# Block loads shared between two DMA queues, and the early loads of a spectral mixer reordered

## What was changed

Four things change. `load_blocks` on SyncE issues only block columns 0 and 2 of each half, and a new `load_blocks` on ScalarE issues columns 1 and 3, for the second block's operand ("x") at place 1 and for the first block's ("u") at place 8. In batch 0 the weights of items 5 to 13 follow directly on those of items 0 to 4, with the last filter loads one by one behind them, the loads of U, the turned matrix and the copies inside, and V behind all of them; ScalarE rounds V in the loop of row sums instead of the loop of frequencies. The last weight matrix of the second block is split in step 1 (places 4 to 7) instead of step 0 (places 12 to 15), and TensorE waits for it in two parts. The load of chunk 2, whose buffer holds that matrix until it is split, moves with it.

```diff
--- before.py
+++ after.py
@@ -469,17 +469,18 @@
                     load_f(1, n)
                 load_w(3)
                 load_w(4)
+                for i in range(A_W, PAIRS):
+                    load_w(i)
+                    if i < A_W + 4:
+                        load_f(2, i - A_W)
+                    if i == 9:
+                        sp.dma_start(w_turned, dft_4_turned).then_inc(u_loaded, 16)
+                        sp.dma_start(u_raw, U.rearrange("(p m) r -> p (m r)", m=H)).then_inc(u_loaded, 16)
+                    if i == 11:
+                        load_raw(1)
+                        sp.dma_start(copies[:], copies_in).then_inc(const_loaded, 16)
                 for k in range(4):
                     sp.dma_start(v_raw[k * RANK:(k + 1) * RANK], V).then_inc(v_loaded, 16)
-                for n in range(4):
-                    load_f(2, n)
-                sp.dma_start(w_turned, dft_4_turned).then_inc(u_loaded, 16)
-                sp.dma_start(u_raw, U.rearrange("(p m) r -> p (m r)", m=H)).then_inc(u_loaded, 16)
-                sp.dma_start(copies[:], copies_in).then_inc(const_loaded, 16)
-                for i in range(A_W, PAIRS):
-                    load_w(i)
-                    if i == 11:
-                        load_raw(1)
                 load_raw(0)
                 sp.dma_start(gains[:], gain.rearrange("(k p) -> p k", p=128), allow_slow_non_contiguous=True).then_inc(gains_loaded, 16)
                 sp.wait_ge(x_summed, PAIRS)
@@ -558,7 +559,7 @@
                 sp.wait_ge(turn_stored[x], 16 * (stored_earlier(x, c) + 1))
                 wait(sp, blocks_taken, KB * n)
                 for k in range(KB):
-                    for a in range(4):
+                    for a in range(0, 4, 2):
                         column = 128 * k + 32 * a
                         sp.dma_start(blocks[32 * a:32 * a + 32, k, 0:w].rearrange("r (b c) -> r b c", c=32),
                                      turn_scr[x][0:w, column:column + 32].rearrange("(b r) c -> r b c", r=32)).then_inc(blocks_loaded, 16)
@@ -582,14 +583,14 @@
                     if t == 0 and p == 10:
                         load_late(1)
                     c = t + 1
-                    if mixed_early(c + 1) and p == 8:
-                        load_tokens(c + 1)
-                    if mixed_late(c) and p == 7:
+                    if mixed_late(c) and p == (8 if c == 2 else 7):
                         if c == 2:
                             sp.wait_ge(late_split, 2 * M)
                         else:
                             all_out_stored(use(0, c // PER_BATCH + 1, 0))
                         load_tokens(c)
+                    if mixed_early(c + 1) and p == 8:
+                        load_tokens(c + 1)
                     if t and p == 1 and by_memory("x", t - 1):
                         load_blocks("x", t - 1)
                     if mixed_early(c) and p == 2:
@@ -638,14 +639,14 @@
                             first = 4 * (2 * (i - 3) + u)
                             done = act.activation(turned[:, :, first:first + 4, :], c_bank(i - 3, u).rearrange("d (k c m) -> d k c m", k=KB, c=4), ACT.Copy)
                         done.then_inc(c_copied, 1)
-                    if 8 <= i < 9 + PER_BATCH:
-                        round_v(i - 8)
                 act.wait_ge(c_copied, PAIRS)
                 for i in range(2):
                     round_c(i)
                 for i in range(PAIRS):
                     if i + 2 < PAIRS:
                         round_c(i + 2)
+                    if 3 <= i < 4 + PER_BATCH:
+                        round_v(i - 3)
                     wait(act, a_out_stored[i % A_OUT], 16 * (i // A_OUT))
                     act.wait_ge(rows_summed, i + 1)
                     act.activation(a_out[i % A_OUT], bank[i % 2][:P, :], ACT.Copy).then_inc(rows_copied, 1)
@@ -748,6 +749,17 @@
                     act.wait_ge(filled, e + 1)
                     act.activation(turned_hi[:, k, 0:w], ring[e % 4][:, 0:w], ACT.Copy).then_inc(hi_done, 1)
 
+            def load_blocks(x, c):
+
+                n, w = TURN[x, c], tiles(c) * 128
+                act.wait_ge(turn_stored[x], 16 * (stored_earlier(x, c) + 1))
+                wait(act, blocks_taken, KB * n)
+                for k in range(KB):
+                    for a in range(1, 4, 2):
+                        column = 128 * k + 32 * a
+                        act.dma_start(blocks[32 * a:32 * a + 32, k, 0:w].rearrange("r (b c) -> r b c", c=32),
+                                      turn_scr[x][0:w, column:column + 32].rearrange("(b r) c -> r b c", r=32)).then_inc(blocks_loaded, 16)
+
             def round_hidden(x, c, m):
                 e, w = ENTRY[x, c, m], tiles(c) * 128
                 act.wait_ge(filled, e + 1)
@@ -765,6 +777,8 @@
                     if t < CHUNKS:
                         round_hidden("a", t, 2 * p)
                         round_hidden("a", t, 2 * p + 1)
+                    if t and p == 1 and by_memory("x", t - 1):
+                        load_blocks("x", t - 1)
                     transform(g + p)
                 for i in range(4):
                     if t and i == 2:
@@ -773,6 +787,8 @@
                     transform(g + 4 + i)
                 for p in range(4):
                     sums_out(g + 8 + p)
+                    if mixed_early(t + 1) and p == 0:
+                        load_blocks("u", t + 1)
                     if t:
                         round_hidden("b", t - 1, 2 * p)
                         round_hidden("b", t - 1, 2 * p + 1)
@@ -1055,9 +1071,9 @@
                         rest_of_turned("x", t - 1)
                     if t < CHUNKS and i % 2 and i < tiles(t):
                         take_first(t, i // 2)
-                    if t == 0:
-                        split_late(0, 2 * i)
-                        split_late(0, 2 * i + 1)
+                    if t < 2:
+                        split_late(t, 2 * i)
+                        split_late(t, 2 * i + 1)
                     transform(g + 4 + i)
                 for p in range(4):
                     if t:
@@ -1075,9 +1091,6 @@
                         take("b", t - 1, i // 2)
                     if t < CHUNKS and i == 2:
                         normalise(t)
-                    if t == 0:
-                        split_late(1, 2 * i)
-                        split_late(1, 2 * i + 1)
                     transform(g + 12 + i)
 
         @block.tensor
@@ -1308,7 +1321,7 @@
                         second("a", t, i)
                     transform(g + 4 + i)
                 if t == 1:
-                    pe.wait_ge(late_split, 2 * M)
+                    pe.wait_ge(late_split, M)
                 for p in range(4):
                     if t:
                         first("b", t - 1, 2 * p)
@@ -1321,6 +1334,8 @@
                 if t + 1 < CHUNKS and not by_memory("u", t + 1):
                     pe.wait_ge(pair_taken, SUM["mix", t + 1, tiles(t + 1) // 2 - 1] + 1)
                     turn("u", t + 1, tokens[(t + 1) % 4])
+                if t == 1:
+                    pe.wait_ge(late_split, 2 * M)
                 for i in range(4):
                     if t and i < tiles(t - 1):
                         second("b", t - 1, i)
```

## The program it belongs to

```python
def reference(x, filt_r, filt_i, U, V, w1_a, w2_a, g_ln, w1_b, w2_b):   # x: 4 x 3136 x 256, f32
    y = irfft(rfft(x, axis=1) * (filt_r + 1j * filt_i), n=3136, axis=1)
    h = y.transpose(0, 2, 1) @ U @ V                     # rank 32 over the sequence
    u = y + h.transpose(0, 2, 1)
    a = u + relu(u @ w1_a) @ w2_a                        # 256 -> 1024 -> 256
    n = (a - mean(a)) / sqrt(var(a) + 1e-6) * g_ln
    return a + relu(n @ w1_b) @ w2_b                     # 256 -> 1024 -> 256
```

## The kernel as it stood

| | before |
|---|---|
| median of 3 runs | 1416.26 us |
| profiled execution: its time, its span | 1415.73 us, 1413.9 us |
| TensorE busy | 1357.6 us (96%) |
| VectorE, ScalarE, GpSimd busy | 816.2, 529.6, 348.9 us |
| TensorE busy, stretch 0 to 30, 30 to 60, 60 to 90 us | 23.36, 15.27, 25.35 us |
| TensorE busy, stretch 90 to 150 us | 55.23 us |
| TensorE busy, stretch 150 to 200 us | 36.42 us, granted clock 0.86 |
| TensorE busy, stretch 200 to 300 us | 99.62 us |
| TensorE busy, stretch 400 to 600, 1200 to 1414 us | 198.60, 205.80 us |
| DMA traffic | 167.72 MB, mean 119 GB/s |

### Profiler output for the unedited kernel

The page is one execution under the profiler, slowest core; times in us unless marked ns, Lnnn a source line. Parts: engine busy times, 40 slices in busy tenths (PEclk is TensorE's granted clock), DMA queues, the critical chain, the costliest instruction groups (busy, mean ns, idle before and its releaser), DMA issues.

```text
span 1413.9 us, 22191 instructions
## 1 busy us (share of the span) xinstructions
PE 1357.6 (96%) x8676; PEld 1213.1 (86%) x8676; DVE 816.2 (58%) x1493; ACT 529.6 (37%) x957; POOL 348.9 (25%) x280
## 2 busy tenths in 40 slices
PE   7688699999999999999999999999999999999998
PEld 6576599899888888988888898998888989899887
DVE  4674777764444568764534578775445555555443
ACT  3354344433444344343434334344423232222222
POOL 3242155522212154532212145441200000000000
PEclk9799899999999999999999999999999999999999
DMA  8647455554345375455355364554332133221200
GB/s 210 149 138 226 130 144 160 138 123 138 103 141 156 95 185 140 120 135 150 88 153 151 102 175 127 147 136 139 101 101 75 34 72 90 75 56 42 60 16 23
DMA packets 277715, 167.72 MB, mean 119 GB/s; under 512 B 189920, under 2 KB 246244, under 8 KB 277372
## 3 DMA queue, kind: packets, MB, share of 16 engines
q1 hardware_dynamic: 256780, 137.40, 37.7%
q10 hardware_dynamic: 20832, 28.91, 6.6%
HBM read 99.01 MB, written 67.24 MB: 118 GB/s over the span
## 4 chain that ended last, share of the span: by engine, by line
PE 88%; DVE 7%; issue 2%; DMA 2%; ACT 0%; SPq 0%; POOL 0%; DVEq 0%; POOLq 0%; ACTq 0%
PE all_bank L104 15%; PE all_bank L105 15%; PE all_bank L106 15%; PE all_bank L1263 12%; PE all_bank L1265 12%; PE all_bank L1264 12%; PE all_bank L1176 1%; PE all_bank L1175 1%; PE all_bank L1105 1%; PE all_bank L1279 1%; DVE all_bank L973 1%; DMA all_in<-in_x 1%; DVE all_chunks L997 1%; DMA pre_in<-in_x 1%; DVE all_turned_lo L984 1%
## 5 line engine op out<-in xcount | busy, mean ns | idle before, releaser
L1263 PE MATMUL all_bank<-all_w_parts,all_hidden_hi 128*128 128x256 f32 x1568 | 441.4, 282 | 0.0
L1264 PE MATMUL all_bank<-all_w_parts,all_hidden_lo 128*128 128x256 f32 x1568 | 440.3, 281 | 0.0
L1265 PE MATMUL all_bank<-all_w_parts,all_hidden_hi 128*128 128x256 f32 x1568 | 440.3, 281 | 0.0
L990 DVE SCALAR_TENSOR_TENSOR all_hidden_lo<-all_bank,all_hidden_hi 128x512 fp32r<-128x512 f32 (+1 forms) x400 | 269.8, 680 | 287.5 <-ACT all_hidden_hi L754 286.9
L754 ACT ACTIVATE all_hidden_hi<-all_bank 128x512 fp32r<-128x512 f32 (+1 forms) x400 | 236.0, 590 | 442.7 <-PE all_bank L106 438.8
L104 PE MATMUL all_bank<-all_turned_lo,all_w_parts 128*128 128x512 f32 (+1 forms) x800 | 314.9, 394 | 17.1 <-DVE all_turned_lo L984 15.6
L105 PE MATMUL all_bank<-all_turned_hi,all_w_parts 128*128 128x512 f32 (+1 forms) x800 | 313.5, 392 | 0.0
L106 PE MATMUL all_bank<-all_turned_hi,all_w_parts 128*128 128x512 f32 (+1 forms) x800 | 313.3, 392 | 0.0
L1263 PEld LDWEIGHTS all_bank<-all_w_parts,all_hidden_hi 128*128 128x128 f32 x1568 | 295.3, 188 | 2.9 <-issue 0.7
L1264 PEld LDWEIGHTS all_bank<-all_w_parts,all_hidden_lo 128*128 128x128 f32 x1568 | 295.6, 189 | 2.0
L1265 PEld LDWEIGHTS all_bank<-all_w_parts,all_hidden_hi 128*128 128x128 f32 x1568 | 295.4, 188 | 0.0
(11 more groups left out here) (118 smaller groups left out, 1416.3 us busy)
## 6 DMA issues: line engine op xcount, KB each, us to landing
all_chunks<-tokens_scr SPq DMA_DIRECT2D x24, 512.0 KB, 5.3
out_y<-all_chunks SPq DMA_DIRECT2D x24, 512.0 KB, 3.1
x_scr<-all_xn SPq DMA_DIRECT2D x23, 512.0 KB, 2.9
all_blocks<-x_scr SPq DMA_DIRECT2D x184, 64.0 KB, 2.7
u_scr<-all_chunks SPq DMA_DIRECT2D x19, 512.0 KB, 3.7
all_blocks<-u_scr SPq DMA_DIRECT2D x152, 64.0 KB, 2.8
all_in<-a_scr SPq DMA_DIRECT2D x42, 224.0 KB, 3.6
c_scr<-all_out ACTq DMA_DIRECT2D x42, 224.0 KB, 3.0
```

The lines of the kernel that those rows point to most:

```text
L990: dve.scalar_tensor_tensor(hidden_lo[:, m, 0:w], ring[e % 4][:, 0:w], 0.0, hidden_hi[:, m, 0:w].bitcast(F32), ALU.max, ALU.subtract).then_ ...
L1263: pe.matmul(to, hidden_hi[:, m, token], lo, start=m == 0, stop=False)
L1264: pe.matmul(to, hidden_lo[:, m, token], hi, start=False, stop=False)
L1265: done = pe.matmul(to, hidden_hi[:, m, token], hi, start=False, stop=m == M - 1)
```

## On the chip

Change in run time: -0.78%.

The changed kernel takes 1404.76 us (median of 4 runs, 1404.54 to 1405.16) against 1415.8 us before (4 runs in the same session): 11.0 us less, ratio 0.9922, 95% interval 0.9905 to 0.994. The profiled execution's span fell from 1413.9 to 1402.7 us.

A forecast was written before the change was run, and what follows sets the result against it. TensorE was taken to set the time almost everywhere, with openings in two waits near the start. Terms -10 + 2 - 7 + 2 + 1 = -12 us gave 1404.3 us, 1403.5 with the clock staying up; range 1393 to 1412.

The forecast's parts named there:

- Batch 0 gives back some 10 us: Batch 0, near the start: with weights in item order, some 10 us of VectorE's 11.7 us wait come back.
- Rounding V in the loop of row sums costs 2 us: Loop of row sums: seven more ScalarE operations of about 0.6 us in a nearly full loop, charged 2 us.
- The late split gives 7 us at the end of step 0 and costs 2 us in step 1: Splitting the last matrix later frees VectorE, 7 us back; sixteen operations in step 1 delay chunk 2's load, 2 us lost.
- a clock that stays up: End of step 0: without the second wait the clock stays up, taking the forecast from 1404.3 to 1403.5 us.
- The block loads cost 1 us in all steps: ScalarE takes four block loads, some 2 us twice a step; it should hardly block, so 1 us for all steps.
- Strongest way to slower: ScalarE's issues delay rounding past TensorE's slack, 1 us twice in each of 20 steps, +40 us: 1443 us; slower given 0.08.

## Looking back

### Why the prediction was right in the sum and wrong in two of its terms

The prediction was 1403.5 us in the range 1393 to 1412; measured were 1404.76 us. The outcome has one main cause: in batch 0 the weights of each item no longer stand behind loads that are needed later. With that reorder alone, nothing else changed but the place where V is rounded, the kernel took 1403.63 us (ratio 0.9925, interval 0.9909 to 0.9941), as much as the whole change gives (0.9922). The other two parts, each alone, gave 1.0033 (splitting the last weights a step later) and 1.0012 (half of the block loads on ScalarE).

- *Batch 0 gives back some 10 us.* Right in mechanism, too small. Item 5's weights were issued at 35.84 us behind V and the last filters, and VectorE stood 11.7 us. The stage became 13.1 us shorter (49.9 to 36.8 us from the first multiplication to the last), because a smaller wait of 1.4 us went with it and VectorE then ran 14 items with no gap, 2.83 us each. Nothing was lost to the transfers: in the stretch 30 to 60 us they rose from 152 to 204 GB/s. Moving V alone back leaves a wait of 4.1 us at item 5, moving all but V one of 4.5 us: both V and the filters with U mattered, by their bytes ahead in the same queue. That SyncE's issuing was itself held up explains little of it. In the three kernels with V alone, all but V or all of these loads moved back, item 5's weights go out 5.5 us after the first multiplication; before, it was 7.4 us, so the hold put them off by 2.0 us.
- *Rounding V in the loop of row sums costs 2 us.* About right. The loop of 14 row sums takes 21.5 us between its first and last copy instead of 20.3, with the seven V operations between them, in the kernel with the reorder alone. From batch 0's last multiplication to step 0's first matmul, the five kernels that round V there take 43.5 to 44.9 us and the three that don't 41.5 to 42.8, 2.0 us on average. In the same five, TensorE's granted clock is 0.85 to 0.91 in the first 20 us of step 0, in the three others 1.00. With the reorder alone this costs next to nothing (104.3 us from step 0's first matmul to chunk 0's store, 104.2 before), as TensorE still waits 8.6 us for VectorE at the end of step 0.
- *The late split gives 7 us at the end of step 0 and costs 2 us in step 1.* This step failed, in its sign. Alone it costs 3 us between step 0's first matmul and chunk 0's store (107.2 us against 104.2), and 0.33% in the timed runs. Reorder and late split together, without ScalarE's block loads, show it again: 107.7 us against 104.3 with the reorder alone. The 7 us did appear where they were forecast: VectorE made the turned operand 7.2 us earlier. The forecast took the wait that ended last for the only one. Behind it stood a second chain that nothing in the change shortens: the last column store, SyncE's wait for it (5.9 us), the loads of the first frequency item, their rounding on ScalarE and GpSimd. TensorE arrived earlier and waited 4.8 us there. The sixteen split operations then stood between VectorE's other work in step 1, and TensorE waited 2.9 us for a multiplication behind them. All waits together were as long as before (13.3 against 13.6 us), in two separate places, and the granted clock fell in both (0.65 and 0.88): TensorE was busy 3.6 us longer for the same matmuls. Nor did the 0.8 us come that the forecast added for a clock that stays up: in the changed kernel TensorE is busy 92.3 us from step 0's first matmul to chunk 0's store, 89.0 before.
- *The block loads cost 1 us in all steps.* Right within the changed kernel: from chunk 0's store to the end it takes 1189.3 us, and 1188.3 with all block loads back on SyncE. Added alone, ScalarE's issues cost 1.4 us from chunk 0's store to chunk 11's and 2.6 us to the end. The forecast had not seen step 0, where ScalarE reaches place 8 of its own program late: its half of the blocks was issued at 137.73 us, SyncE's at 122.62 us, and VectorE waited 6.3 us for it. Taking ScalarE's half away again removed that wait and gained nothing (1404.43 us): TensorE then waited 3.1 us for the first frequency item, and its granted clock was lower.
- *Strongest way to slower: ScalarE's issues delay its rounding past TensorE's slack in each step, 1443 us.* It happened once, in step 0. There ScalarE issues its four blocks ahead of the rounding of a column item (changed kernel, ScalarE, 125 to 150 us):

```profile
137.73 2.12 ACTq L760 DMA_DIRECT2D all_blocks<-u_scr  x4
139.95 0.63 ACT L722 ACTIVATE all_part_hi<-all_in 112x512 fp32r<-112x512 f32 x1 [2.60 <-issue]
```

  Before, the same rounding stood 0.44 us idle and not 2.60, and TensorE's wait for that item was 2.47 us and not 4.63. In the steps of the stretch 400 to 600 us it did not happen: with ScalarE issuing four loads in 2.76 us, TensorE is busy 198.4 us there, against 198.6 before.

So the sum came out in part by luck: batch 0 gave 3 us more than its term, while the late split gave none of its 5. What stays open is the size of the late split's loss within the changed kernel: between step 0's first matmul and chunk 0's store it shows 105.9 us, against 104.3 with the reorder alone, each from one trace, and the timed runs (1404.76 and 1403.63 us) don't tell the two apart.

The Trainium skill bears on the block loads. Its page "DMA: Bandwidth & Descriptors", section "Issuing engines are not separate DMA queues", says that transfers started by different engines end on the same 16 DMA engines, and that a second issuer saves only the time of issuing. The runs agree: half of the block loads on ScalarE's queue, alone, gave a ratio of 1.0012, and in the changed kernel no half of them lands sooner. From issue to landing the second block's 64 KB loads take 3.0 us (median) from SyncE and 4.0 us from ScalarE, against 2.7 us before.

### What to carry to other kernels

Order the loads of one queue by when they are needed, and count the bytes ahead of the load that the pacing engine waits for; a large load that is needed last costs about its transfer time if it stands early (8.6 us of batch 0 for V's 1.57 MB). Before charging the removal of a wait as a gain, look for the next chain that ends just behind it: a wait that two chains share moves, and where it broke in two here, the granted clock fell twice. A load given to another engine goes out when that engine's program gets there, not when the data is ready, and its issue delays what stands behind it in that program (2.2 us here).

### What the runs showed of the hardware that was not expected

The split operations became slower where they moved to. Before, each of the eight copies took 283 to 294 ns and each of the eight subtractions 424 to 426 ns. In step 1, where GpSimd works, some took up to 1306 and 1403 ns. The first of them with the late split alone (VectorE, 180 to 187 us), and what GpSimd does at that time (170 to 202 us):

```profile
180.29 0.30 DVE L963 CAST all_w_parts<-all_chunks 128x256 fp32r<-128x256 f32 x1
180.62 1.40 DVE L965 TENSOR_TENSOR all_w_parts<-all_chunks,all_w_parts 128x256 fp32r<-128x256 f32 x1
181.94 1.31 DVE L963 CAST all_w_parts<-all_chunks 128x256 fp32r<-128x256 f32 x1
183.28 1.39 DVE L965 TENSOR_TENSOR all_w_parts<-all_chunks,all_w_parts 128x256 fp32r<-128x256 f32 x1
...
185.97 0.28 DVE L963 CAST all_w_parts<-all_chunks 128x256 fp32r<-128x256 f32 x1
186.28 0.43 DVE L965 TENSOR_TENSOR all_w_parts<-all_chunks,all_w_parts 128x256 fp32r<-128x256 f32 x1
```
```profile
180.33 1.40 POOL L838 TENSOR_TENSOR all_direct<-all_direct,all_cross 120x512 f32<-120x512 f32 x1 [4.41 <-DVE all_cross L879]
181.69 1.40 POOL L849 TENSOR_TENSOR all_w_lo<-all_w,all_w_hi 120x464 fp32r<-120x464 f32 x1
183.05 1.33 POOL L852 TENSOR_TENSOR all_part_lo<-all_in,all_part_hi 112x512 fp32r<-112x512 f32 x1
184.35 1.47 POOL L858 TENSOR_TENSOR all_y_lo<-all_direct,all_y_hi 120x512 fp32r<-120x512 f32 x1
```

The three slow ones, at 180.62, 181.94 and 183.28 us, end within 0.3 us of the end of a GpSimd operation each (181.73, 183.09 and 184.38 us), and the two after the last GpSimd operation are short again. That they waited for GpSimd is read from these times; no run took GpSimd's operations away. The Trainium skill, page "SBUF — State Buffer", section "Who interferes with whom", says that a VectorE operation with two SBUF inputs contends with a GpSimd operation that reads SBUF, and that copies and casts in a two-port mode contend too, where whoever issues first holds the shared ports for its whole instruction and the other is blocked. The trace agrees, with 1.40 us for a subtraction that takes 0.43 us alone; whether the casts ran in such a mode no run here shows.

SyncE's issues are also not free of the queue: with V and the filters ahead, issuing U took 4.50 us and the copies 4.61 us in the kernel before, against 0.94 and 2.52 us with V moved behind them, and 0.43 and 0.60 us in the changed kernel.
